# A new order for the start of a fused attention, gated-convolution and feed-forward kernel

### What does this kernel compute?

```python
# attention: 4 batches x 8 heads x 768 rows x 64, chunks of 32 rows; each chunk sees
# 16 rows to its left, itself, 8 to its right, and 8 memory rows
scores = scale * q_c @ k_full.T
a = exp(scores - max(scores)); a = a / (sum(a) + 1e-09)
x = (a @ v_full) laid out as [batch, 768, 512]
# gated stage: five causal taps per channel
gate = sigmoid(sum_k conv_w[k] * xp[:, k:k + S, :])
x = (gate * (x @ w_val)) @ w_out                 # 512 x 512 twice
# feed-forward with layer norm
xn = (x - mean(x)) / sqrt(var(x) + 1e-06) * g_ln
out = x + relu(xn @ w_ch1) @ w_ch2               # 512 x 2048, 2048 x 512
```

### What was edited?

In the beginning TensorE transposes units 1 and 2 together, between the value products of units 0 and 1; VectorE takes unit 0's sums ahead of unit 1's maxima; ScalarE copies unit 0's transposed probabilities ahead of unit 2's exponentials; GpSimd scales the three units without a weight split between them. Unit 3's transpose moves into the projection of tile 0, ahead of the last sub-tile's second half; its value product and unit 4's scores go behind the projection, ahead of the transposes of the normalised rows. Tile 0's tables follow: one unit fewer, convolution and projection a step earlier, the splits of `w_1` spread over more steps. Two weight remainders (8, 9) and one remainder of x go from VectorE to GpSimd, and some accumulator banks are used otherwise.

```diff
-LO_ON_DVE = {2, 3, *range(2 * KB, PIECES)}
+LO_ON_DVE = {2, 3, *range(2 * KB + 2, PIECES)}
 def pv_at(t):
-    return {1: 3, 3: 4, 6: 5, 11: 6} if t == 0 else {0: b + 1, 3: b + 2, 10: b + 3}
+    return {2: b + 1, 5: b + 2, 10: b + 3} if t == 0 else {0: b + 1, 3: b + 2, 10: b + 3}
 def qk_at(t):
-    return {0: 4, 3: 5, 6: 6, 11: 7} if t == 0 else {0: b + 2, 3: b + 3, 10: b + 4}
+    return {2: b + 2, 5: b + 3, 10: b + 4} if t == 0 else {0: b + 2, 3: b + 3, 10: b + 4}
 def conv_at(t):
-    return {6 + j: j for j in range(KB)} if t == 0 else {4 + j: j for j in range(KB)}
+    return {(5 if t == 0 else 4) + j: j for j in range(KB)}
-W1_AT = {0: 2, 2: 2, 3: 2, 5: 2, 8: 1, 9: 1, 10: 1, 11: 1}
+W1_AT = {0: 2, 2: 1, 3: 1, 4: 1, 6: 1, 7: 2, 8: 1, 9: 1, 10: 1, 11: 1}
...
             qk(2)
-            for U in range(SUB):
-                transpose_first(U)
-                pv_first(U)
+            transpose_first(0)
+            pv_first(0)
+            transpose_first(1)
+            transpose_first(2)
+            pv_first(1)
+            pv_first(2)
             val_first()
...
             qk(3)
             for s in range(SUB):
+                if s == SUB - 1:
+                    transpose_first(3)
                 project_part(s, 2)
                 project_part(s, 3)
+            pv_first(3)
+            qk(4)
             for s in range(SUB):
                 transpose_xn(0, s)
...
                     if s in pv_at(t):
-                        U = pv_at(t)[s]
-                        pv_first(U) if U < FIRST else pv(U)
+                        pv(pv_at(t)[s])
...
-                    if t == 0 and s == 0:
-                        transpose_first(3)
... ScalarE
+            first_t_to_sbuf(0)
+            exps(2)
             split_hi(0)
-            exps(2)
-            first_t_to_sbuf(0)
...
             exps(3)
+            y_to_sbuf(0, 0)
+            y_to_sbuf(0, 1)
+            first_t_to_sbuf(3)
             for s in range(SUB):
                 round_xt(0, s)
-            for s in range(SUB):
-                y_to_sbuf(0, s)
+            y_to_sbuf(0, SUB - 1)
+            round_x(3)
+            exps(4)
... VectorE
             maxes(0)
+            inverses(0)
             maxes(1)
-            inverses(0)
             maxes(2)
             inverses(1)
             inverses(2)
...
-            for n in range(9, EARLY):
-                split_lo(n)
-            maxes(3)
+            apply_gate(0, 2)
+            apply_gate(0, 3)
+            maxes(3)
             halo(1)
+            split_lo(10)
+            split_lo(11)
+            inverses(3)
             moments(0, 0)
             moments(0, 1)
             normalize(0, 0)
             moments(0, 2)
             normalize(0, 1)
             normalize(0, 2)
-            inverses(3)
             for s in range(SUB):
                 xt_lo_part(0, s)
+            x_to_sbuf(3)
+            maxes(4)
... GpSimd
             scale_probs(0)
-            split_lo(0)
             scale_probs(1)
             scale_probs(2)
+            split_lo(0)
```

More of the change, by code:

```diff
@@ L52, in pv_at @@
     b = SUB * (t + 1)
-    return {1: 3, 3: 4, 6: 5, 11: 6} if t == 0 else {0: b + 1, 3: b + 2, 10: b + 3}
+    return {2: b + 1, 5: b + 2, 10: b + 3} if t == 0 else {0: b + 1, 3: b + 2, 10: b + 3}
 def qk_at(t):
     b = SUB * (t + 1)
-    return {0: 4, 3: 5, 6: 6, 11: 7} if t == 0 else {0: b + 2, 3: b + 3, 10: b + 4}
+    return {2: b + 2, 5: b + 3, 10: b + 4} if t == 0 else {0: b + 2, 3: b + 3, 10: b + 4}
 def inverses_at(t):
     b = SUB * (t + 1)
-    return {1: 4, 4: 5, 7: 6, 12: 7} if t == 0 else {1: b + 2, 4: b + 3, 11: b + 4}
+    return {0: b + 1, 3: b + 2, 6: b + 3, 11: b + 4} if t == 0 else {1: b + 2, 4: b + 3, 11: b + 4}
 def transposes_at(t):
@@ L69, in transposes_at @@
     both = (0, 1)
-    return {1: (4, both), 4: (5, both), 10: (6, both), 13: (7, (0,)), 14: (7, (1,))} if t == 0 else {
-        1: (b + 2, both), 8: (b + 3, (0,)), 9: (b + 3, (1,)), 13: (b + 4, (0,)), 14: (b + 4, (1,))}
+    first = {1: (b + 1, both), 4: (b + 2, both)} if t == 0 else {1: (b + 2, both)}
+    return first | {8: (b + 3, (0,)), 9: (b + 3, (1,)), 13: (b + 4, (0,)), 14: (b + 4, (1,))}
 def conv_at(t):
-    return {6 + j: j for j in range(KB)} if t == 0 else {4 + j: j for j in range(KB)}
+    return {(5 if t == 0 else 4) + j: j for j in range(KB)}
 def taps_at(t):
-    return 6 if t == 0 else 3
+    return 5 if t == 0 else 3
 def sigmoid_at(t):
@@ L86, in val_at @@
 def val_at(t):
-    return {7 + j: j for j in range(KB)} if t == 0 else {6 + j: j for j in range(KB)}
+    return {6 + j: j for j in range(KB)}
 def project_at(t):
-    return {12 + s: s for s in range(SUB)} if t == 0 else {11 + s: s for s in range(SUB)}
+    return {11 + s: s for s in range(SUB)}
 def norm_at(t):
     return {s + 1: sub for s, sub in project_at(t).items()}
-W1_AT = {0: 2, 2: 2, 3: 2, 5: 2, 8: 1, 9: 1, 10: 1, 11: 1}
+W1_AT = {0: 2, 2: 1, 3: 1, 4: 1, 6: 1, 7: 2, 8: 1, 9: 1, 10: 1, 11: 1}
 assert EARLY + sum(W1_AT.values()) == PIECES
@@ L200, in first_t_bank @@
         def first_t_bank(U):
-            return acc[U][:, :] if U < SUB else m1[:, :]
+            return acc[U][:, :] if U < SUB else z[:, 0, :]
         def pv_first_at(U, i, hp):
@@ L224, in y_source @@
         def y_source(n, s):
-            return y[n % 2][:, s, :] if n > 0 else acc[s][:, :]
+            return y[n % 2][:, s, :] if n > 0 or s < SUB - 1 else acc[s][:, :]
         def xt_bank(n, s):
             if n == 0:
-                return [z[:, 1, :], m1[:, :], z[:, 0, :]][s]
+                return [z[:, 1, :], z[:, 0, :], acc[0][:, :]][s]
             return [m1[:, :], scores[:, 0, :], scores[:, 1, :]][s]
@@ L248, in build @@
         w_hi_done, dve_lo_done, pool_lo_done = sem("w_hi_done"), sem("dve_lo_done"), sem("pool_lo_done")
+        gain_done = sem("gain_done")
         w2_hi_done, w2_lo_done = sem("w2_hi_done"), sem("w2_lo_done")
@@ L255, in build @@
         xraw_done, xhi_done, xlo_done = sem("xraw_done"), sem("xhi_done"), sem("xlo_done")
-        xlo_dve_done = sem("xlo_dve_done")
         halo_done, tap0_done, tap_done, gate_done = sem("halo_done"), sem("tap0_done"), sem("tap_done"), sem("gate_done")
@@ L294, in probs_read @@
                 eng.wait_ge(pt_done, U - FIRST + 1)
[L296 to L301, removed]
         def piece(n):
@@ L379, in _ @@
             load_v(3)
+            load_piece(EARLY - 1)
             load_qk(4)
-            load_piece(EARLY - 1)
             load_v(4)
@@ L389, in _ @@
             load_qk(5)
+            load_v(5)
+            load_qk(6)
             w1_next = EARLY + SUB
@@ L443, in transpose_first @@
                     pe.wait_ge(ident_here, 16)
+                if U == SUB:
+                    pe.wait_ge(gate_done, KB)
                 for i in range(HH):
@@ L456, in pv_first @@
                     wait(pe, xraw_done, U - 1)
+                else:
+                    pe.wait_ge(h_done, KB)
                 for c in range(CPU):
@@ L489, in val_first @@
                         pe.matmul(val_bank(0, j), wv[0][:, k, j * P:(j + 1) * P], x_hi[:, k, :], start=k == 0, stop=False)
-                pe.wait_ge(xlo_done, SUB - 1)
-                pe.wait_ge(xlo_dve_done, 1)
+                pe.wait_ge(xlo_done, SUB)
                 lo_wait(pe, 1)
@@ L504, in val @@
                 if j == 0:
-                    pe.wait_ge(xlo_done, SUB * (n + 1) - 1)
+                    pe.wait_ge(xlo_done, SUB * (n + 1))
                 elif n > 0:
@@ L540, in transpose_xn @@
                 if n == 0:
-                    if s != 1:
+                    if s == 0:
                         pe.wait_ge(gate_done, KB)
+                    elif s == 1:
+                        pe.wait_ge(first_t_done, FIRST)
                     else:
-                        pe.wait_ge(h_done, KB)
+                        pe.wait_ge(yout_done, 1)
                 elif s == 0:
@@ L698, in y_to_sbuf @@
                         act.wait_ge(pv_done, SUB)
-                        act.wait_ge(xn_done, SUB)
                     if n == 1:
                         lo_wait(act, PIECES - 1)
+                if n == 0 and s == SUB - 1:
+                    act.wait_ge(xn_done, SUB)
                 act.activation(y[n % 2][:, s, :], y_bank(n, s), ACT.Copy).then_inc(yout_done, 1)
@@ L716, in _ @@
             exps(1)
+            first_t_to_sbuf(0)
+            exps(2)
             split_hi(0)
-            exps(2)
-            first_t_to_sbuf(0)
             split_hi(1)
-            round_x(0)
             split_hi(2)
             first_t_to_sbuf(1)
+            round_x(0)
+            first_t_to_sbuf(2)
             split_hi(3)
-            first_t_to_sbuf(2)
+            split_hi(4)
+            split_hi(5)
             round_x(1)
+            split_hi(6)
             round_x(2)
@@ L729, in _ @@
             first_tap(0, 1)
-            split_hi(4)
-            split_hi(5)
+            split_hi(7)
+            split_hi(8)
             gate_sigmoid(0, 0)
```

(45 more changed lines are left out.)

### What did one profiled run look like?

The page is one execution under the profiler, slowest core; times in us unless marked ns, Lnnn a source line. Parts: engine busy times, 40 slices in busy tenths (PEclk is TensorE's granted clock), DMA queues, the critical chain, the costliest instruction groups (busy, mean ns, idle before and its releaser), DMA issues.

```text
span 768.9 us, 14056 instructions
## 1 busy us (share of the span) xinstructions
PE 743.4 (97%) x5904; PEld 665.1 (87%) x5904; DVE 397.4 (52%) x796; ACT 210.8 (27%) x380; POOL 134.0 (17%) x130
## 2 busy tenths in 40 slices
PE   3879999999999999999999999999999999999998
PEld 3859887789988899888988889888998899889897
DVE  4777875566435564366544664356643655123112
ACT  3554533223121323123221232212322223111110
POOL 3424433211110111101120111201111011110000
PEclk9999999999999999999999999999999999999999
DMA  9536954375243442345324552426523433225341
GB/s 326 172 104 200 342 162 161 110 234 165 83 138 115 174 157 89 112 151 196 107 82 151 177 180 83 137 90 200 165 83 103 136 103 105 83 83 165 123 136 69
DMA packets 37870, 110.56 MB, mean 144 GB/s; under 512 B 4528, under 2 KB 4656, under 8 KB 37808
## 3 DMA queue, kind: packets, MB, share of 16 engines
q1 hardware_dynamic: 37808, 109.67, 43.4%
HBM read 94.97 MB, written 14.68 MB: 143 GB/s over the span
## 4 chain that ended last, share of the span: by engine, by line
PE 90%; DVE 6%; issue 1%; ACT 1%; DMA 1%; SPq 0%; POOL 0%; ACTq 0%; DVEq 0%; POOLq 0%
PE acc L418 12%; PE z L418 12%; PE z L420 11%; PE z L419 11%; PE acc L420 11%; PE acc L419 11%; PE m L420 5%; PE m L418 5%; PE m L419 5%; PE m L478 3%; PE scores L434 2%; DVE w_lo L795 1%; DVE gate_xn L885 1%; DMA k<-in_k_t 1%; PE scores L551 1%
## 5 line engine op out<-in xcount | busy, mean ns | idle before, releaser
L919 DVE SCALAR_TENSOR_TENSOR hid_lo<-z,hid_hi 128x384 fp32r<-128x384 f32 x128 | 71.3, 557 | 273.1 <-ACT hid_hi L713 272.8
L418 PE MATMUL z<-xt_hi,w_hi 128*128 128x384 f32 x512 | 173.8, 340 | 2.5 <-DVE xt_lo L914 2.1
L420 PE MATMUL z<-xt_hi,w_lo 128*128 128x384 f32 x512 | 172.7, 337 | 0.0
L419 PE MATMUL z<-xt_lo,w_hi 128*128 128x384 f32 x512 | 172.5, 337 | 0.0
L713 ACT ACTIVATE hid_hi<-z 128x384 fp32r<-128x384 f32 x128 | 62.8, 491 | 358.4 <-PE z L420 358.3
L418 PE MATMUL acc<-w,hid_hi 128*128 128x512 f32 x384 | 154.4, 402 | 0.0
L420 PE MATMUL acc<-w,hid_lo 128*128 128x512 f32 x384 | 152.2, 396 | 0.0
L419 PE MATMUL acc<-w,hid_hi 128*128 128x512 f32 x384 | 151.9, 396 | 0.0
L418 PEld LDWEIGHTS z<-xt_hi,w_hi 128*128 128x128 f32 x512 | 96.4, 188 | 9.2 <-DVE xt_lo L914 2.4
L419 PEld LDWEIGHTS z<-xt_lo,w_hi 128*128 128x128 f32 x512 | 96.4, 188 | 5.3
L420 PEld LDWEIGHTS z<-xt_hi,w_lo 128*128 128x128 f32 x512 | 96.5, 189 | 0.0
(11 more groups left out here) (126 smaller groups left out, 805.2 us busy)
## 6 DMA issues: line engine op xcount, KB each, us to landing
w<-w_kept SPq DMA_DIRECT2D x112, 512.0 KB, 3.3
k<-in_k_t SPq DMA_DIRECT2D x23, 384.0 KB, 5.7
w_kept<-w SPq DMA_DIRECT2D x16, 512.0 KB, 5.2
v<-in_v_w SPq DMA_DIRECT2D x20, 384.0 KB, 5.0
out_y<-y SPq DMA_DIRECT2D x24, 256.0 KB, 4.4
q<-in_q_t SPq DMA_DIRECT2D x23, 256.0 KB, 5.1
stage<-in_w SPq DMA_DIRECT2D x18, 256.0 KB, 4.4
y<-in_w SPq DMA_DIRECT2D x14, 256.0 KB, 4.1
```

Source lines behind the costliest of these rows:

```text
L418: pe.matmul(dst, sh, mh, start=first, stop=False)
L419: pe.matmul(dst, sh, ml, start=False, stop=False)
L420: return pe.matmul(dst, sl, mh, start=False, stop=last)
L919: dve.scalar_tensor_tensor(hid_lo[j % 2][:], z[:, j % 2, 0:TILE], 0.0, hid_hi[j % 2][:].bitcast(F32), ALU.max, ALU.subtract).then_inc(hidl ...
```

### How fast was the old version?

| what | value |
|---|---|
| median of 3 runs | 768.82 us |
| the profiled execution: its own time, its span | 770.67 us, 768.9 us |
| TensorE matmul busy (PE) | 743.4 us, 97% of the span |
| VectorE busy (DVE) | 397.4 us, 52% |
| ScalarE busy (ACT) | 210.8 us, 27% |
| GpSimd busy (POOL) | 134.0 us, 17% |
| scaling of one unit's probabilities, L1018, GpSimd, mean | 1123 ns |
| one tap of the convolution, L885, VectorE, mean | 654 ns |

### What happened to the run time?

Run time stayed within half a per cent, up by 0.38%.

The changed kernel takes 772.09 us, the kernel before 769.43 us in the same set of runs; the ratio is 1.0038 (95% interval 1.0023 to 1.0052). It is slower by 2.7 us between the medians (2.9 us by the ratio), where 6.4 us less were forecast. One execution of 2550 us is left out of that ratio.

The account below looks back on a forecast made before the run. TensorE, busy 97% of the span, was taken to bound the kernel. The first block's 4.2 us, the second's 1 and the clock's 1.2 summed to 6.4 us less, or 762.4 us, between 758.5 and 766.5.

Parts of the forecast that it names:

- The step that failed: First tile's steps: they should stay bound by TensorE; no size was given.
- The clock: Around the first step: granted clock 0.83 over 10 us lost 1.7 us; shorter gaps may bring 1.2 us back.
- its way to the other side: Late unit 3, then splits and earlier convolution starve the first tile: about 772 us; slower by over 0.3% had chance 0.06.
- The first two terms of the sum: Beginning: 4.2 us from shorter waits up to the value projection, about 1 us net around the normalisation.
- that term: Around the normalisation: unit 3's and 4's work fills waits, less 2.5 to 3 us for unit 3's transpose; net about 1 us.
- The first half: In the projection: unit 3's chain stands about 6 us before its transpose, and the normalisation queues behind it on VectorE.
- The second: First tile's steps: later `w_1` splits and the convolution a step earlier starve them, and the gain is eaten.

Follow-up runs that it names:

- the kernel with both single repairs: The changed kernel with unit 4's value product at step 3 instead of 2 and the old spread of the weight splits: 766.39 us, ratio 0.9952.

### Why was the prediction wrong: the beginning won its microseconds, the first tile's new tables lost more?

The main cause: the first tile's new tables cost 8.6 us, and the reordered beginning wins 5.9 us. With the new beginning and the old tables the kernel took 763.5 us, against 769.4 before and 772.1 with the whole change.

**The step that failed** is the sentence that the first tile's steps should stay bound by TensorE. The forecast gave no reckoning for it, and its sum had no term for these steps; their new tables cost 8.6 us. TensorE has to wait in a step when the chain that feeds it is longer than the time up to it. In the new tables unit 4's value product stands one step behind the step that makes its transposed probabilities, instead of two. Sums (0.67 us) end on VectorE, GpSimd scales (1.04 us), VectorE transposes (3.58 us), and only then TensorE may start: it stood 2.55 us for unit 4 and 2.39 us for unit 5, which has the same step less, in the changed kernel's trace. With unit 4's product a single step later, and nothing else changed, its wait was gone and the kernel took 767.3 us. Unit 5's product was not moved alone.

**The clock was counted on the wrong side.** 1.2 us were to come back from shorter gaps. The fall to a granted clock of 0.83 between 50 and 60 us of the kernel before did go, but a like one came between 40 and 50 us, behind the new wait of unit 3's transpose, and behind unit 4's wait the granted clock was 0.73 over 10 us and 0.86 over 5 us, a loss of 3.4 us by estimate. With that wait removed the clock in that stretch was 1.00; with the wait kept and only the weight splits put back it was 0.69. So the clock lost behind the wait of 2.55 us was more than the wait. Unit 5's wait, nearly as long, was followed by no fall.

**The weight splits were left out of the sum.** Spread over steps 4, 6 and 7 they stand on VectorE ahead of unit 5's transposes and of the convolution, each with 0.57 or 0.58 us of waiting for ScalarE. With the old spread alone the kernel took 768.0 us: unit 5's wait fell from 2.4 to 1.2 us, the gated products' from 3.5 to 1.5 us, and an up step's 0.9 us went. The forecast named these splits as a danger, but only in its way to the other side.

**The sum closes.** The changed kernel's trace has 2.55 + 2.39 + 3.5 + 0.9 = 9.3 us of waits in the first tile and 3.4 us of clock behind unit 4's wait. The trace with the old tables has 1.1 + 1.9 + 0.4 = 3.4 us of waits in their place and no fall of the clock there. The difference, 9.3 us, stands beside 9.1 us between the two from the first down step to the end (713.9 and 704.7 us).

**The first two terms of the sum were about right.** 4.2 us were forecast up to the value projection: it starts at 22.79 instead of 26.50 us, 3.7 us (3.7 to 4.7 us in the five traces with the new beginning). Unit 3's transpose was to wait 2.5 to 3 us within the projection: it waited 2.1 us. With unit 3's and unit 4's work done ahead of the normalisation a further net gain of about 1 us was forecast: at the first down step, where both kernels have done the same matmuls, the changed one is 4.4 us ahead, 0.7 us more. One reading under that term was wrong: of the three waits of the transposes of normalised rows only two (1.7 and 1.1 us) stood around the first normalisation. The third (1.8 us) stands at 149 us, near the end of the first tile's steps.

**That the beginning alone won 5.9 us, close to the 6.4 us forecast, is luck in part.** Its profiled execution is 6.9 us shorter than that of the kernel before, and 4.9 us of these were won at the first down step. Another 2.0 us came behind it, where the kernel before has a fall to 0.83 between 150 and 160 us that the trace with the new beginning and the old tables has not, behind a wait of 1.85 us in both. The forecast had no term for this, and the 1.2 us of clock that it had did not come back.

**The other side was named but priced too low.** The forecast's way to about 772 us had a late unit 3 and the first tile starved by splits and convolution; slower by over 0.3% had a chance of 6 in 100. The first half did not come. The second did for the splits, and besides them by way of the transposes, which the forecast had not looked at. That the time came to 772.1 us is therefore no proof of that path. What the convolution's earlier step cost by itself was not measured.

That TensorE was busy 96% of the span told nothing of this: its busy time differs by 0.8 us between the kernels (744.2 and 743.4). The Trainium skill warns of it ("Perfetto Trace Analysis", section "Identifying the Most-Contended Engine"): matmul busy share is not a good measure of how close TensorE is to its limit. The trace here agrees: the share was 97% before and 96% after, the matmuls that started 0.43 us apart counted as busy like those 0.23 us apart, and the waits in the list showed the loss.

Open: how the last 2.9 us between the kernel with both single repairs (766.4 us) and the one with the old tables (763.5 us) divide. The intervals of the two overlap. In their profiled executions the two take the same time from the first down step to the end (705.0 and 704.7 us), although unit 5's wait (1.7 us) and one gated product's (1.5 us) are left in the first; the rest lies in the beginning, where both run the same program.

### What carries over to other kernels?

When a table moves a consumer to an earlier step, add up the latency of the chain that feeds it across the engines (here sums, scaling, transposes: over 5 us) against the time between the two places, not the busy time of each engine per step. Test a reordered beginning and its new schedule apart: here one was worth 5.9 us and the other cost 8.6 us, and together they looked like a small loss. And give a new wait of TensorE a price for the clock that may fall behind it: here 3.4 us behind one wait of 2.55 us, nothing behind one of 2.39 us.

### What had not been expected of the hardware

Two waits of TensorE of nearly the same length in one trace of the changed kernel had different costs: behind 2.55 us (62.17 to 64.72) the granted clock was 0.73 in the stretch from 60 to 70 us, and 512-column matmuls started 0.43 us apart; behind 2.39 us (83.40 to 85.79) the clock of the stretch from 85 to 95 us was 1.00. The same wait at the same place of the program had different costs in two kernels, too: a transpose of normalised rows waited 1.85 us in the kernel before, and the granted clock fell to 0.83 between 150 and 160 us; with the new beginning and the old tables it waited 1.85 us, and the clock stayed at 1.00. So the length of a wait alone did not decide here whether the clock fell; no run shows what did.
